# Allocating three 518-column tiles last in SBUF

### Which function is being tuned?

```python
w = softmax(weight)                                  # 8 heads x 7 taps
x = causal_conv(x_in, w)                             # (2, 4096, 192) -> (8192, 192)

h = x @ w_in                                         # layer 1: 192 -> 2048
g = h * np.clip(h + 3.0, 0.0, 6.0) / 6.0
x = g @ w_out                                        # 2048 -> 192

h = x @ w_in2                                        # layer 2
P = a[0] + a[1] * h + a[2] * h**2 + a[3] * h**3
Q = 1.0 + abs(b[0]) * abs(h) + abs(b[1]) * h**2
return (P / (Q + 1e-06)) @ w_out2
```

### What was edited?

The three tiles of 518 columns (two `raw_a`, one `raw_b`) are allocated after the tiles of 512 columns and not in the middle of them. After it every tile that TensorE streams begins 128 bytes past a multiple of 256. No instruction, wait or order of work is changed.

```diff
         xb_hl = [[sb(f"x{l}b_hl{i}", BLK, F32R) for i in range(2)] for l in range(2)]
-        raw_a = [sb(f"raw_a{i}", XW) for i in range(2)]
-        raw_b = sb("raw_b", XW)
         conv_a, conv_b = sb("conv_a", BLK), sb("conv_b", BLK)
...
         g2 = [sb(f"g2_{i}", BLK) for i in range(2)]
         g2_hi = [sb(f"g2_hi{i}", BLK, F32R) for i in range(2)]
         g2_lo = [sb(f"g2_lo{i}", BLK, F32R) for i in range(2)]
+        raw_a = [sb(f"raw_a{i}", XW) for i in range(2)]
+        raw_b = sb("raw_b", XW)
         tap = [sb("tap_a", K), sb("tap_b", K)]
```

### What did one profiled run look like?

One profiled execution on the slowest core, in us unless ns is written; L12 is line 12 of the kernel. 1 busy time (PEld: TensorE's weight loads), 2 busy tenths in 40 slices (PEclk: granted clock), 3 DMA queues, 4 the chain that ended last, 5 costly groups with the idle time before them and its releaser, 6 DMA issues.

```text
span 1306.4 us, 19385 instructions
## 1 busy us (share of the span) xinstructions
PE 1227.2 (94%) x5120; PEld 963.6 (74%) x5120; DVE 1209.9 (93%) x1806; ACT 1173.7 (90%) x2207; POOL 1052.9 (81%) x822
## 2 busy tenths in 40 slices
PE   2789999999999999999999999999999999999776
PEld 2567787777778777787777778787777877888654
DVE  6889999999999999998999999999999999988797
ACT  3459999999999999999999999999999999999896
POOL 3568888888888888887898888888888888988665
PEclk9989999999999999999999999999999999999898
DMA  3230000010000000000000100000000000000000
GB/s 103 73 99 8 3 21 1 1 30 1 21 1 21 10 1 20 1 20 10 21 0 1 29 1 21 1 19 11 1 20 1 20 1 13 1 1 13 1 13 12
DMA packets 10005, 21.00 MB, mean 16 GB/s; under 512 B 1712, under 2 KB 1712, under 8 KB 9904
## 3 DMA queue, kind: packets, MB, share of 16 engines
q1 hardware_dynamic: 9904, 20.01, 5.4%
HBM read 13.72 MB, written 6.29 MB: 15 GB/s over the span
## 4 chain that ended last, share of the span: by engine, by line
PE 36%; DVE 29%; ACT 17%; issue 16%; POOL 1%; ACTq 0%; DMA 0%; DVEq 0%; SPq 0%; POOLq 0%
PE h L227 18%; DVE num L332 5%; DVE h L364 4%; ACT g_hi L388 3%; ACT num L315 3%; DVE g L371 3%; DVE num L337 3%; DVE conv_b L486 3%; DVE r L298 3%; ACT sqr L326 2%; ACT h L354 2%; PE y0b_acc L244 2%; DVE den L359 2%; PE y0b_acc L245 2%; PE y1a_acc L239 2%
## 5 line engine op out<-in xcount | busy, mean ns | idle before, releaser
L344 POOL TENSOR_TENSOR den<-den,sqr 128x512 f32<-128x512 f32 x256 | 339.3, 1326 | 189.9 <-ACT sqr L326 168.2
L308 POOL TENSOR_TENSOR g_lo<-r,g_hi 128x512 fp32r<-128x512 f32 x256 | 346.4, 1353 | 33.1 <-ACT g_hi L388 32.4
L382 POOL TENSOR_TENSOR g_lo<-g,g_hi 128x512 fp32r<-128x512 f32 x256 | 331.9, 1297 | 2.5 <-ACT g_hi L388 2.5
L298 DVE SCALAR_TENSOR_TENSOR r<-r,h 128x512 f32<-128x512 f32 x256 | 174.8, 683 | 37.0 <-ACT r L292 37.0
L337 DVE SCALAR_TENSOR_TENSOR num<-num,coef,h 128x512 f32<-128x512 f32 x256 | 191.1, 747 | 8.6
L388 ACT ACTIVATE g_hi<-r 128x512 fp32r<-128x512 f32 x256 | 166.5, 651 | 29.1 <-DVE r L298 23.9
L364 DVE SCALAR_TENSOR_TENSOR h<-num,coef,h 128x512 f32<-128x512 f32 x256 | 191.3, 747 | 0.0
L332 DVE TENSOR_TENSOR num<-num,h 128x512 f32<-128x512 f32 x256 | 174.4, 681 | 16.2 <-issue 5.8
L354 ACT ACTIVATE h<-rsq 128x512 f32<-128x512 f32 x256 | 155.1, 606 | 37.8 <-DVE num L337 37.1
L359 DVE SCALAR_TENSOR_TENSOR den<-den,h 128x512 f32<-128x512 f32 x256 | 173.8, 679 | 10.2 <-ACT h L354 8.1
L315 ACT ACTIVATE num<-h,coef 128x512 f32<-128x512 f32 x256 | 179.3, 700 | 0.0
(11 more groups left out here) (88 smaller groups left out, 2887.2 us busy)
## 6 DMA issues: line engine op xcount, KB each, us to landing
stage_w<-w_pack SPq DMA_DIRECT2D x16, 448.0 KB, 3.3
raw_a<-x_a SPq DMA_DIRECT2D x16, 259.0 KB, 3.6
out<-y_a SPq DMA_DIRECT2D x16, 256.0 KB, 2.6
raw_b<-x_b SPq DMA_DIRECT2D x16, 129.5 KB, 2.8
out<-y_b SPq DMA_DIRECT2D x16, 128.0 KB, 2.4
coef<-coefs SPq DMA_DIRECT2D x1, 3.0 KB, 1.8
tap_a<-taps SPq DMA_DIRECT2D x1, 3.5 KB, 1.7
tap_b<-taps SPq DMA_DIRECT2D x1, 3.5 KB, 2.2
```

Of the source, the lines that this page charges most:

```text
L298: eng.scalar_tensor_tensor(out=r[:, :], in0=r[:, :], scalar=1.0, in1=h1_of(q), op0=ALU.min, op1=ALU.mult).then_inc(S["gate1"], 1)
L308: eng.tensor_tensor(g1_lo[q.off % 2][:, :], r1[q.off % 2][:, :], f32(g1_hi[q.off % 2][:, :]), ALU.subtract).then_inc(S["g1lo"], 1)
L344: eng.tensor_tensor(d, d, sqr[q.off % 2][:, :], ALU.add).then_inc(S["den_sum"], 1)
L382: eng.tensor_tensor(g2_lo[q.off % 2][:, :], g2[q.off % 2][:, :], f32(g2_hi[q.off % 2][:, :]), ALU.subtract).then_inc(S["g2lo"], 1)
```

### How fast was the old version?

| | us |
|---|---|
| median of 3 runs | 1309.71 (1308.1 to 1310.52) |
| profiled execution | 1308.21 |
| its span | 1306.4 |
| PE busy | 1227.2 (94%) |
| DVE busy | 1209.9 (93%) |
| ACT busy | 1173.7 (90%) |
| POOL busy | 1052.9 (81%) |
| PE weight loads | 963.6 (74%) |

### What was expected?

TensorE was taken to bound the middle of the run. From 1309.7 us, 0.04 us a step over 256 steps gave 10 us, of which 70%, 7 us, was counted: 1302.7 us, range 1298 to 1310 us.

### Did it help?

Change in run time: -0.17%.

The changed kernel takes 1306.95 us (median of 20 runs, 1304.38 to 1308.69), the kernel before 1309.28 us on the same occasions (20 runs, 1307.18 to 1310.83). The ratio is 0.9983, with a 95% interval of 0.9976 to 0.9990: 2.3 us (0.17%) faster, a third of the 7 us forecast.

What follows compares the result with a forecast made beforehand.

Steps and rivals of the forecast that it cites:

- TensorE sets the pace in the middle of the run: From 400 to 1000 us TensorE was taken as the limit: 98 to 99% busy, three recorded waits totalling 8.7 us.
- Not all of this reaches the end, I count 70%: Of the 10 us gain, 7 us would show, as VectorE comes last in convolution-tap steps and TensorE doesn't pace start and drain.
- 4 ns for each output matmul, 10 us in all: Output products, streaming g tiles, would match input products: 0.04 us less per 4.66 us step, 10 us over 256 steps.
- the accumulation pattern: Rival cause of the output products' 4 ns gap: nothing moves, time stays 1309.7 us; chance of within 0.2% was 0.25.
- With all tiles at one phase VectorE meets more collisions: Slower case: 10 ns on each of VectorE's seven operations a step, 18 us over 256 steps, about 1328 us; chance 0.06.
- 72 bytes past a multiple of 256: Tiles allocated after the three 518-column ones would move down 6216 bytes, 72 more than a multiple of 256, padding aside.

### Why was the prediction wrong?

**The main cause of the small gain.** Up to the last convolution operation it is VectorE, with the waits that it and ScalarE have for each other, that sets the pace of this kernel, and not TensorE. The change moved the tiles that TensorE's output products stream (the g tiles) from 224 to 128 bytes past a multiple of 256. It made TensorE's part of a step shorter, from 4.66 to 4.54 us, but a step took 4.79 us before and after (766.88 and 767.19 us for 160 steps), and no wait of VectorE or ScalarE over 0.15 us between 400 and 1000 us ended on TensorE in either kernel. The freed time came back as waiting for VectorE: 18.6 us of weight-load waits for the PSUM bank that VectorE's gate has to leave became 36.9 us. With six of the seven convolution taps taken from VectorE, the kernel in the old order fell to 1277.9 us with TensorE's work untouched, and the same change of order then brought 19.8 us more (1258.07 us) where it had brought 2.3 us.

**"TensorE sets the pace in the middle of the run": wrong, and the step that failed.** It was argued from TensorE being 98 to 99% busy and from 8.7 us of recorded waits in 600 us. Both mislead. The busy share counts overlapping matmuls whose ends are modelled: a matmul is shown as 0.40 us long though the next starts 0.23 us later, so short gaps vanish in it. And the list held the waits of the matmuls alone, while the weight loads ahead of them waited more (18.6 us for the input product's wait for the gate from 200 to 1160 us, against 4.5 us for the matmuls). What would have told it stood in the profile before the change: 125 steps in the 600 us from 400 to 1000 us are 4.80 us a step, and twenty matmuls back to back are 4.66. The difference of 0.14 us a step is slack, and larger than the 0.04 us a step that the change was forecast to bring.

**"Not all of this reaches the end, I count 70%": wrong in size.** Of the 31 us that 0.12 us in 256 steps come to, 2.3 us showed, 7%. The 70% was not worked out from the slack. VectorE was rightly named as an engine that comes last, but not in every step with a convolution tap: with one undisturbed tap it takes 4.49 us, less than TensorE's 4.66. Its slow steps, up to 5.7 us, are those with a tap of 1.2 us in place of 0.75, started while GpSimd was busy, or with the operations that make layer 2's tiles. What counts is the sum over the 16 steps of a block: 76.7 us at VectorE's pace (16 x 4.79) against 74.6 at TensorE's (16 x 4.66). The likely reason why the quick steps do not wait for TensorE is that it runs ahead in the slow ones, as far as the four PSUM banks of the input products let it; no run tested this. The forecast also had the gain in the middle and not near the end. It came late, after the last convolution operation, where TensorE does set the pace: twelve steps went from 54.37 to 52.96 us.

**The nearness of the forecast is luck.** 1302.7 us is only 4.3 us from the measured 1306.95, because two errors opposed each other. The matmuls could give 31 us where 10 were forecast, and 7% of it reached the end where 70% was counted. With the matmuls' gain right and the 70% kept, the forecast would have been a gain of 22 us.

**"4 ns for each output matmul, 10 us in all": right in kind, too small.** The phase of the g tiles (the bytes by which they lie past a multiple of 256) is what makes TensorE faster. With the g tiles alone at 128 bytes past a multiple of 256, g matmuls are 227.0 ns apart; with them alone at 224, 234.5 ns. Between the two full kernels it was 7.6 ns (234.6 to 227.0), not 4. The estimate took the input products next to them as the undisturbed measure, but these were slowed too, by 2.2 ns in the full kernels and 3.7 ns (230.6 to 226.9) in the two kernels without six of the taps, though their own tiles never moved. A neighbour in the same queue is no clean reference. The other cause that was thought of, the accumulation pattern, falls: it is the same in all these kernels.

**"With all tiles at one phase VectorE meets more collisions": did not come.** VectorE's operations take 747, 681 and 680 ns before and 747, 682 and 680 ns after, GpSimd's 1353 and 1351 ns. The Trainium skill's page "SBUF — State Buffer", section "SBUF: two separate sides", says that on the engines' side only the pair of ports shared by GpSimd and VectorE causes contention. For TensorE one run agrees with that as far as it goes: with the tiles of the other engines moved and the streamed ones left, its matmuls stayed at 234.5 and 230.5 ns. VectorE's long convolution operations, which start while GpSimd is busy, are in both kernels alike: 60 of 146 take over 1 us in each.

**The distance of the tiles.** The sum took 72 bytes past a multiple of 256 and the build has 96. Nothing in the forecast hung on it.

### What carries over to other kernels?

Before costing a gain on an engine that looks full, divide a stretch by its number of steps and compare that with the sum of the engine's start-to-start spacings; here 4.80 against 4.66 us said that TensorE had slack, whatever its busy share. Look at the waits of weight loads as well as those of matmuls, and whether any wait of the other engines ends on the one to be sped up. A tile of odd width in the middle of the allocation shifts all that follow: put it last if TensorE streams what follows. Here the shift cost 7.6 ns of each 512-column matmul that streams a shifted tile, and undoing it gave 1.6% in the kernel with the lightened VectorE, where TensorE is mostly the limit. Phases other than 128 and 224 were not tried, so these runs do not say which grid counts.

### What did the runs show of the hardware that was not expected?

- A 128 x 512 matmul in fp32r costs 227 ns from start to start with its streamed tile 128 bytes past a multiple of 256, and 234.6 ns with it 224 bytes past, at a granted clock of 1.00 in both.
- The Trainium skill's page "SBUF — State Buffer", section "Specifications (TRN2)", gives SBUF lines of 16 bytes. Both phases are multiples of 16, so going by that line size alone they would cost the same; 7.6 ns were measured between them, and the measurement decides.
- The slower streams also delay matmuls that stream from unmoved tiles, by 2 to 4 ns each. In the kernel before the spacings alternate, from 226.2 ns (`x0b_hl`, high weights) to 239.4 ns (`y0b_acc<-g_lo`), and even out to between about 226.7 and 229.4 ns with the change. How one matmul's phase reaches the next was not tried and stays open.
